# The q and k loads as one single tile, two pairs and fourteen threes, with squares by operand and another order around the scores

**Profile.** The page is one execution under the profiler, slowest core; times in us unless marked ns, Lnnn a source line. Parts: engine busy times, 40 slices in busy tenths (PEclk is TensorE's granted clock), DMA queues, the critical chain, the costliest instruction groups (busy, mean ns, idle before and its releaser), DMA issues.

```text
span 1019.7 us, 13197 instructions
## 1 busy us (share of the span) xinstructions
PE 1014.8 (100%) x4608; PEld 858.5 (84%) x4608; DVE 724.4 (71%) x1195; ACT 675.8 (66%) x1189; POOL 31.4 (3%) x38
## 2 busy tenths in 40 slices
PE   9999999999999999999999999999999999999998
PEld 8888888888888888888888888888888888888887
DVE  6999766667667666666558677867777777777665
ACT  7898877777777777777666556555555556555454
POOL 5700000000000000000000000000000000000000
PEclk9999999999999999999999999999999999999999
DMA  9800121140130131125361001002002002000001
GB/s 364 315 21 22 33 81 48 51 137 32 67 137 31 68 121 49 68 77 190 114 210 63 1 25 58 1 1 80 1 1 81 1 1 82 1 1 35 6 0 42
DMA packets 33874, 69.27 MB, mean 68 GB/s; under 512 B 2832, under 2 KB 18704, under 8 KB 33808
## 3 DMA queue, kind: packets, MB, share of 16 engines
q1 hardware_dynamic: 33232, 67.25, 18.9%
q10 hardware_dynamic: 576, 1.18, 0.3%
HBM read 44.56 MB, written 23.86 MB: 67 GB/s over the span
## 4 chain that ended last, share of the span: by engine, by line
PE 99%; DMA 0%; ACT 0%; ACTq 0%; issue 0%
PE psum L537 32%; PE psum L539 32%; PE psum L538 32%; PE psum L544 3%; DMA qk<-in_k 0%; PE psum L589 0%; ACT out_buf L1022 0%; PE psum L600 0%; ACTq L740 0%; PE psum L591 0%
## 5 line engine op out<-in xcount | busy, mean ns | idle before, releaser
L885 ACT ACTIVATE g_hi<-g 128x496 fp32r<-128x496 f32 (+1 forms) x384 | 237.7, 619 | 200.1 <-DVE g L1196 76.3
L1186 DVE TENSOR_TENSOR g_lo<-g,g_hi 128x496 fp32r<-128x496 f32 (+1 forms) x384 | 260.2, 678 | 137.7 <-ACT g_hi L885 135.4
L537 PE MATMUL psum<-g_hi,wout_hi 128*128 128x496 f32 (+1 forms) x768 | 295.4, 385 | 0.0
L539 PE MATMUL psum<-g_hi,wout_lo 128*128 128x496 f32 (+1 forms) x768 | 295.4, 385 | 0.0
L538 PE MATMUL psum<-g_lo,wout_hi 128*128 128x496 f32 (+1 forms) x768 | 295.4, 385 | 0.0
L539 PE MATMUL psum<-xop_hi,win_lo 128*128 128x496 f32 (+1 forms) x672 | 258.5, 385 | 0.0
L537 PE MATMUL psum<-xop_hi,win_hi 128*128 128x496 f32 (+1 forms) x672 | 258.4, 385 | 0.0
L538 PE MATMUL psum<-xop_lo,win_hi 128*128 128x496 f32 (+1 forms) x672 | 258.4, 385 | 0.0
L537 PEld LDWEIGHTS psum<-g_hi,wout_hi 128*128 128x128 f32 x768 | 144.2, 188 | 26.6
L538 PEld LDWEIGHTS psum<-g_lo,wout_hi 128*128 128x128 f32 x768 | 144.2, 188 | 26.5
L539 PEld LDWEIGHTS psum<-g_hi,wout_lo 128*128 128x128 f32 x768 | 144.2, 188 | 26.5
(11 more groups left out here) (105 smaller groups left out, 694.4 us busy)
## 6 DMA issues: line engine op xcount, KB each, us to landing
up_parts<-park_up SPq DMA_DIRECT2D x8, 896.0 KB, 4.3
qk<-in_q SPq DMA_DIRECT2D x15, 384.0 KB, 9.4
qk<-in_k SPq DMA_DIRECT2D x13, 384.0 KB, 10.8
stage_o<-in_w_out SPq DMA_DIRECT2D x16, 256.0 KB, 3.4
down_parts<-park_down SPq DMA_DIRECT2D x8, 512.0 KB, 2.9
raw<-in_vT SPq DMA_DIRECT2D x8, 496.0 KB, 4.8
x_tiles<-out_buf SPq DMA_DIRECT2D x8, 496.0 KB, 2.9
raw<-x_tiles SPq DMA_DIRECT2D x8, 496.0 KB, 4.2
```

The lines of the kernel that those rows point to most:

```text
L537: pe.matmul(out, a_hi, b_hi, start=start and i == 0, stop=False, **more)
L539: last = pe.matmul(out, a_lo, b_hi, start=False, stop=stop and i == len(operands) - 1, **more)
L885: act.activation(g_hi[:, tile, 0:W], g[:, tile, 0:W], ACT.Copy).then_inc(g_hi_made[tile], 1)
L1186: dve.tensor_tensor(g_lo[:, tile, 0:W], g[:, tile, 0:W], g_hi[:, tile, 0:W].bitcast(F32), ALU.subtract).then_inc(g_split[tile], 1)
```

**Timings so far.**

| | before |
|---|---|
| device time, median of 3 runs | 1021.64 us (1021.59 to 1022.3) |
| span of the profiled execution | 1019.7 us |
| PE busy | 1014.8 us (100%) |
| VectorE busy | 724.4 us (71%) |
| ScalarE busy | 675.8 us (66%) |
| GpSimd busy | 31.4 us (3%) |
| PE's share of the chain of work that ended last | 99% |
| granted TensorE clock, mean | 1.000 |
| moved by DMA in the first of 40 slices (25.5 us each) | 364 GB/s |

**Computes.**

```python
qn = q / (np.linalg.norm(q, axis=1, keepdims=True) + 1e-06)   # over the 6016 tokens
kn = k / (np.linalg.norm(k, axis=1, keepdims=True) + 1e-06)
s = kn.transpose(0, 2, 1) @ qn / tau                            # 256 x 256
a = exp(s - s.max(-1)); a /= a.sum(-1) + 1e-09
x = v @ a
r = np.maximum(x @ w_in, 0.0); x = (r * r) @ w_out              # first MLP
h = x @ w_in2; y = np.maximum(0.01 * h, h) @ w_out2             # second MLP
```

**Change tried.** The tiles come as chunks of 1, 2, 2 and then fourteen times 3 tiles. The second edge tile, which the kernel before loaded behind its third chunk, is gone, and the tiles from the third full chunk on lie in chunks of the same borders as before with numbers higher by two. Each of q and k has its own semaphore per slot. ScalarE squares one operand of a chunk at a time, up to 768 columns, into one of three places of two PSUM banks; VectorE adds each into a sum of three tiles' width per operand, cleared at the start, and reduces q's to one tile's width before PE sums it over the partitions. For k PE does this with six small products instead of two. The sums stand before the first and second tile of their chunk and not before its third. VectorE makes the low part of the first two weight chunks in halves: one before the norms, one between the first scores and the first numerators, two between those and the second scores.

```diff
-EDGES = 2
-MAIN_CHUNKS = (0, 1, 2, 4, 3, 5, 7, 6, 9, 11, 8, 10)
-TAIL_CHUNKS = (13, 14, 12)
-SPLIT_CHUNKS = (3, 6, 8, 10, 12)
+SIZES = (1, 2, 2) + (3,) * 14
+MAIN_CHUNKS = (0, 1, 2, 3, 4, 6, 5, 7, 9, 8, 11, 13, 10, 12)
+TAIL_CHUNKS = (15, 16, 14)
+SPLIT_CHUNKS = (5, 8, 10, 12, 14)
 SPLIT_PLACES = (2, 0, 1, 3, 2)
-CAST_BY_ACT = 8
-EARLY_CHUNKS = 2
-EDGES_AFTER = 2
-SQ_BANKS = 6
+CAST_BY_ACT = 10
+EARLY_CHUNKS = 3
+SQ_PLACES = 3
 WARM_UP = 6
+Q_SUMS_AT = 0
+K_SUMS_AT = 1
...
-        sq_sum = at("sq_sum", [P, 2, 2, C], F32, o_xh0 + 49152)
-        edge = at("edge", [P, EDGES, 2, C], F32, o_xh0 + 55296)
+        sq_sum = at("sq_sum", [P, 2, QK_TILES, C], F32, o_xh0 + 49152)
+        first_tile = at("first_tile", [P, 2, 1, C], F32, o_xh0 + 55296)
...
-        sq = [banks[i].rearrange("p (i c) -> p i c", i=2) for i in range(SQ_BANKS)]
-        k_sums = banks[2][:, 0:2 * CB].rearrange("p (b two) -> p b two", two=2)
-        q_sums = banks[3][:, 0:C]
+        def sq_place(n):
+            i = 2 * (n % SQ_PLACES)
+            return psum[:, i:i + 2, :].rearrange("p a c -> p (a c)")
+        k_sums = banks[3][:, 0:2 * CB].rearrange("p (b two) -> p b two", two=2)
+        q_sums = banks[2][:, 0:C]
...
+        def slot_of(c):
+            return (c - 1) % QK_SLOTS if c > 0 else QK_SLOTS
+        def tiles_of(c):
+            return qk[:, slot_of(c), :, 0:SIZES[c], :] if c > 0 else first_tile[:, :, :, :]
+        def chunk_tokens(c):
+            return bass.ds(sum(SIZES[0:c]), SIZES[c])
+        def wait_loaded(engine, c, i):
+            engine.wait_ge((q_loaded, k_loaded)[i][slot_of(c)], 16 * (max(c - 1, 0) // QK_SLOTS + 1))
...
-            def chunk_tokens(c):
-                return bass.ds(EDGES + c * QK_TILES, QK_TILES)
-            def load_chunk(c):
-                if c >= QK_SLOTS:
+            for c in range(EARLY_CHUNKS):
+                sp.dma_start(tiles_of(c)[:, 0, :, :], q_t[:, chunk_tokens(c), :]).then_inc(q_loaded[slot_of(c)], 16)
+            for c in range(EARLY_CHUNKS, QK_CHUNKS):
+                if c > QK_SLOTS:
                     wait_taken(sp, c - QK_SLOTS)
-                    sp.wait_ge(squared, square_of(c - QK_SLOTS, QK_TILES - 1) + 1)
+                    sp.wait_ge(squared, square_of(c - QK_SLOTS, 1) + 1)
                 for i, src in enumerate((q_t, k_t)):
-                    sp.dma_start(qk[:, c % QK_SLOTS, i, :, :], src[:, chunk_tokens(c), :]
-                                 ).then_inc(qk_loaded[c % QK_SLOTS], 16)
-            sp.dma_start(edge[:, 0, 0, :], q_t[:, 0, :]).then_inc(edge_loaded[0], 16)
-            for c in range(EARLY_CHUNKS):
-                sp.dma_start(qk[:, c, 0, :, :], q_t[:, chunk_tokens(c), :]).then_inc(qk_loaded[c], 16)
-            for c in range(EARLY_CHUNKS, QK_CHUNKS):
-                load_chunk(c)
-                if c == EDGES_AFTER:
-                    for i, src in enumerate((q_t, k_t)):
-                        sp.dma_start(edge[:, 1, i, :], src[:, 1, :]).then_inc(edge_loaded[1], 16)
+                    sp.dma_start(tiles_of(c)[:, i, :, :], src[:, chunk_tokens(c), :]
+                                 ).then_inc((q_loaded, k_loaded)[i][slot_of(c)], 16)
...
-            pool.wait_ge(normed, 3)
+            pool.wait_ge(normed, 5)
             pool.tensor_tensor(raw_row(0, T1), raw_row(0, B12), raw_row(0, B11), ALU.subtract).then_inc(x0_sums[T1], 1)
             pool.wait_ge(x0_sums[T1], 1)
             pool.tensor_tensor(raw_row(0, T2), raw_row(0, B22), raw_row(0, T1), ALU.subtract).then_inc(x0_sums[T2], 1)
-            pool.wait_ge(w_split, 2)
+            pool.wait_ge(w_split, 3)
             pool.tensor_tensor(raw_row(0, T3), raw_row(0, B22), raw_row(0, B12), ALU.subtract).then_inc(x0_sums[T3], 1)
-            pool.wait_ge(w_split, 4)
+            pool.wait_ge(w_split, 5)
...
-                    if c == TAIL_CHUNKS[-2] and t == QK_TILES - 1:
+                    if c == TAIL_CHUNKS[-2] and t == Q_SUMS_AT:
                         pe.wait_ge(constants, 1)
-                        pe.wait_ge(chunk_added, TILES - 1)
-                        pe.matmul(q_sums, ones[:, :], sq_sum[:, 0, 0, :], start=True, stop=True).then_inc(q_sums_ready, 1)
+                        pe.wait_ge(q_totalled, 1)
+                        pe.matmul(q_sums, ones[:, :], q_total[:, :], start=True, stop=True).then_inc(q_sums_ready, 1)
+                    if c == TAIL_CHUNKS[-2] and t == K_SUMS_AT:
+                        pe.wait_ge(squares_added, 2 * QK_CHUNKS)
                         for b in range(CB):
-                            total = pe.matmul(k_sums[:, b, :], sq_sum[:, 0, 1, b * P:(b + 1) * P], ones[:, 0:2],
-                                              start=True, stop=True)
+                            for part in range(QK_TILES):
+                                total = pe.matmul(k_sums[:, b, :], sq_sum[:, 1, part, b * P:(b + 1) * P], ones[:, 0:2],
+                                                  start=part == 0, stop=part == QK_TILES - 1)
...
-                pe.wait_ge(w_split, f + 1 if f == 0 else f + 2)
+                pe.wait_ge(w_split, 2 * f + 2 if f < 2 else f + 3)
...
-            def square_tile(m, held):
-                if m < 2:
-                    place = sq_sum[:, m, :, :]
-                else:
-                    place = sq[m % SQ_BANKS]
-                    if m >= 2 + SQ_BANKS:
-                        act.wait_ge(chunk_added, m - 1 - SQ_BANKS)
-                act.activation(place, held, ACT.Square).then_inc(squared, 1)
             for c in range(QK_CHUNKS):
-                slot = c % QK_SLOTS
-                act.wait_ge(qk_loaded[slot], 32 * (c // QK_SLOTS + 1))
                 if c == CAST_BY_ACT:
                     high = qk_hi[SPLIT_CHUNKS.index(c)]
+                    wait_loaded(act, c, 0)
+                    wait_loaded(act, c, 1)
                     for t in range(QK_TILES):
-                        act.activation(high[:, :, t, :], qk[:, slot, :, t, :], ACT.Copy).then_inc(act_hi, 1)
-                for t in range(QK_TILES):
-                    square_tile(square_of(c, t), qk[:, slot, :, t, :])
-                if c == EDGES_AFTER:
-                    for t in range(EDGES):
-                        act.wait_ge(edge_loaded[t], 32)
-                        square_tile(square_of(c, QK_TILES + t), edge[:, t, :, :])
+                        act.activation(high[:, :, t, :], tiles_of(c)[:, :, t, :], ACT.Copy).then_inc(act_hi, 1)
+                for i in range(2):
+                    m = square_of(c, i)
+                    wait_loaded(act, c, i)
+                    if m >= SQ_PLACES:
+                        act.wait_ge(squares_added, m - SQ_PLACES + 1)
+                    act.activation(squares_of(c, i), tiles_of(c)[:, i, :, :], ACT.Square).then_inc(squared, 1)
...
             weights_hi(0)
-            weights_hi(1)
             act.wait_ge(q_sums_ready, 1)
             act.activation(q_norm[:, :], q_sums, ACT.Sqrt).then_inc(q_rooted, 1)
             act.wait_ge(k_sums_ready, 1)
             act.activation(k_norm[:, :], k_sums[:, :, 0], ACT.Sqrt).then_inc(k_rooted, 1)
             act.activation(warm[:, 1:2], ones[:, 0:1], ACT.Exp)
+            weights_hi(1)
             x_high(0, 0)
             weights_hi(2)
...
-            for m in range(2, TILES):
+            dve.memset(sq_sum[:, :, :, :], 0.0).then_inc(sums_cleared, 1)
+            def add_squares(c, i):
+                m = square_of(c, i)
+                total = sq_sum[:, i, 0:SIZES[c], :]
                 dve.wait_ge(squared, m + 1)
-                if m > 3:
-                    dve.wait_ge(chunk_added, m - 3)
-                half, added = sq_sum[:, m % 2, :, :], sq[m % SQ_BANKS]
-                dve.tensor_tensor(added if m == TILES - 2 else half, half, added, ALU.add).then_inc(chunk_added, 1)
-            dve.wait_ge(chunk_added, TILES - 2)
-            dve.tensor_tensor(sq_sum[:, 0, :, :], sq_sum[:, 0, :, :], sq[(TILES - 2) % SQ_BANKS],
-                              ALU.add).then_inc(chunk_added, 1)
+                if m >= 2:
+                    dve.wait_ge(squares_added, m - 1)
+                else:
+                    dve.wait_ge(sums_cleared, 1)
+                dve.tensor_tensor(total, total, squares_of(c, i), ALU.add).then_inc(squares_added, 1)
+            for c in range(QK_CHUNKS - 1):
+                for i in range(2):
+                    add_squares(c, i)
+            add_squares(QK_CHUNKS - 1, 0)
+            dve.wait_ge(squares_added, square_of(QK_CHUNKS - 1, 0) + 1)
+            dve.tensor_reduce(q_total[:, :], sq_sum[:, 0, :, :].rearrange("p t c -> p c t"), AX_X,
+                              ALU.add).then_inc(q_totalled, 1)
+            add_squares(QK_CHUNKS - 1, 1)
...
-            weights_lo(0)
+            weights_lo_half(0, 0)
             dve.wait_ge(tau_loaded, 16)
             dve.tensor_scalar(tau_neg[:, :], tau_c[:, :], -1.0, None, ALU.mult).then_inc(normed, 1)
             dve.wait_ge(q_rooted, 1)
...
```

(66 more changed lines are left out.)

7 lines of the change are left out of this document (3 added, 4 removed).

**Estimate beforehand.** PE, busy 1014.8 of 1019.7 us, was taken as the bound. 1021.64 us less 0.5 (start), plus 0.7 (six products) and 0.7 (order) gave 1022.5; possible slack made it 1022.2 us, range 1020.6 to 1023.8 us.

**After the run.** About level: a run takes 0.29% more time than it did.

| | before | after |
|---|---|---|
| device time, median | 1021.62 us (7 runs, 1021.58 to 1022.43) | 1024.62 us (7 runs, lowest 1024.29) |
| ratio | | 1.0029, 95% interval 1.0018 to 1.0039 |
| span of the profiled execution | 1019.7 us | 1022.8 us |
| PE busy | 1014.8 us | 1016.2 us |
| VectorE, ScalarE busy | 724.4, 675.8 us | 727.7, 674.1 us |

The change made the kernel 3.0 us slower, where 0.6 us had been forecast; a slowdown of over 0.2%, which is what came (0.29%), had been given a chance of 0.09. One of the seven executions took 1129.99 us at a mean granted clock of 0.851, and the comparison leaves it out.

A forecast was written before the change was run, and what follows sets the result against it.

The forecast's parts named there:

- the first 55 us: Start of the kernel: the change can act only through PE's idle time and PE's own work there.
- the new order around the scores: Behind the scores: two weight halves push the second scores back, 0.5 us stall at the fold and 0.2 us at the transposes.
- PE's wait at the fold: Fold on PE: the second weight half ends later than the fold's second unit wants it, 0.5 us of stall.
- called the two even: Before the first exponentials: earlier norms and the second weight chunk's cast on ScalarE cancel; the 0.23 us idle stays.
- the gain of the start: Second chunk, two tiles instead of three: 256 KB less take about 0.7 us, of which 0.5 us count as gained.
- 0.59 us for the first tile: Start of PE: the first tile is done in 0.59 us, before 0.94 us idle for the next chunk's k half.
- counted bytes at a fixed rate: First loads: 256 KB less, at the profile's 364 GB/s in the first slice, take about 0.7 us.
- The six products: k's sums on PE: six small products instead of two; four more cost about 0.7 us.
- wider squares and additions: ScalarE and VectorE: they relieve these engines, which are not on the path; no time counted.

**Why the prediction was wrong.**

The change made the kernel 3.0 us slower (1024.62 against 1021.62 us). The forecast was 1022.2 us with a range up to 1023.8 us. Its direction and its place, the first 55 us, were right; two terms of its sum failed.

**The main cause is the new order around the scores, and its price was mis-sized.** The forecast took 0.7 us for it: two weight halves on VectorE between the first numerators and the second scores, with 0.5 us of PE's wait at the fold (the products that multiply the exponentials into the first MLP's weights) and 0.2 us at the second transposes. With the old order put back, and all else as changed, the kernel took 1022.96 us, so the order cost 1.66 us. The time between PE's first and second transposes (of the exponentials of each half) went from 4.28 us before to 5.50 us with the change and back to 4.22 us. The forecast followed only VectorE, and put the wait in the wrong place: in the changed kernel PE did not idle at the fold, and 1.04 us at the second transposes. There the second scores were made at 47.74 us, but the exponentials stood in ScalarE's queue behind a cast that waited for a difference on GpSimd, and this difference had a gate on VectorE's weight halves that the new order moved from about 43.9 to 47.3 us. The exponentials ran at 50.06 us only. With the gate one step earlier the kernel took 1024.12 us, and with the exponentials ahead of that cast 1023.80 us; each frees a part and then meets VectorE's halves, which is the part that the forecast had seen. A further 0.2 us is at the first transposes: the moved cast of a weight chunk holds the first exponentials on ScalarE. The forecast had set this against the earlier sums and called the two even; with that cast alone put back the stretch from q's sum to the first transposes was 0.21 us shorter.

**The step that failed outright is the gain of the start.** The forecast said that a chunk of two tiles in place of three gives back 0.5 us of PE's 0.94 us idle. It lost 0.5 to 0.6 us instead: with one, three and one tiles first, the kernel took 1024.02 us against 1024.62, and with the old order also put back 1022.48 against 1022.96. Each difference is smaller than its interval, but they agree, and so do the load rates. The chunk did land earlier (PE began on it at 5.42 us and not 5.69), and its hole shrank from 0.94 to 0.46 us, but PE is bound by the load stream longer than that hole shows. In the kernel before, PE turned to the chunk of tiles 14 to 16 at 14.53 us, and ScalarE, which waits for the same k load, went on at 14.51 us: the load landed just as PE came, with no slack, so a timeline of PE without a hole hid a limit. In the changed kernel ScalarE got it at 15.21 us and PE at 15.32, after 0.47 us idle. From 2 to 10 us the stream moved 356 GB/s, and 378 to 383 GB/s wherever three tiles came second. The forecast counted bytes at a fixed rate, but the rate changed with the sizes of the first loads. (It also read 0.59 us for the first tile; the view began in its middle, and the tile's four products took 1.18 us. The sum does not use this.)

**The six products were sized nearly right.** The forecast had 0.7 us for summing k over the partitions with six small products in place of two. Tripling the products in the kernel before took it to 1022.48 us, 0.96 us more than the kernel before on that chip (1021.52); taking four away from the kernel with the start and the order repaired gained 0.75 us (1022.48 to 1021.73).

**The sum closes.** 0.5 to 0.6 us for the loads, 1.66 us for the order and 0.75 to 0.96 us for the products are 2.9 to 3.2 us, and 3.0 us were measured. With intervals of some 1.8 us each this closing is partly luck, but PE's own timeline adds up in the same way: of the 2.92 us by which the first product of the MLPs came later, 0.62 us lie before the sums, 1.02 us from there to the first transposes, 1.22 us from there to the second and 0.06 us behind them. With all three undone and the squares by operand kept, the time was 1021.73 us, the same as before (ratio 1.0003, interval 0.9995 to 1.0012). That wider squares and additions lie off the path was forecast, and holds. It is also why they brought nothing. That kernel left out two thirds of k's squares to be rid of four products; reducing k's sum on VectorE instead gave no gain in the changed kernel (1024.81 us). Together with the two repairs and q's reciprocal moved ahead it took 1023.12 us, but there the moved reciprocal also held GpSimd back. So no complete kernel of these runs beats the one before.

What stays open is why short first loads lower the rate. Too few bytes under way is one reading: with one, one and three tiles first (1025.79 us, against 1022.96 us with 1, 2, 2 in the same order) the DMA engines were only 0.71 busy from 4 to 5 us. But with 1, 2, 2 tiles they were busy nearly all the time at the lower rate, and the issues on SyncE's queue were stretched whenever the rate was low (up to 0.91 us with 1, 2, 2 tiles, up to 0.60 us with three tiles second). No run varied the issues alone.

**What to carry to other kernels.**

When work is moved between engines, follow the first instruction that needs it to the end of its own queue: a gate that looks harmless on GpSimd held a cast on ScalarE and with it exponentials that did not depend on either. A gate that counts steps, as GpSimd's on VectorE's norms, means another step as soon as the order changes. An idle time of zero in front of a load is no slack; compare when the data landed with when it was asked for, since a gain ahead of such a place is given back there. And try the parts of a change one by one: here none of the three parts gained anything in the time, and they cost 0.5 to 1.7 us each.

**What the runs showed of the hardware that was not expected.**

The same first products of PE ran at two speeds from one execution to the next, in kernels whose start was the same. The first tile took 1.18 us for four records in the profile before, and 2.07 us in the kernel before with six products for k, where single records of it lasted 634 to 794 ns (417 ns in the mean before). The timeline of PE there:

```profile
3.51 2.07 PE L544 MATMUL psum<-edge 128*128 128x256 f32 x4
6.06 9.81 PE L544 MATMUL psum<-qk 128*128 128x256 f32 x36 [0.47 <-DMA qk<-in_k]
```

Thirty-six records took 9.81 us, 8.04 us before, and the first three-pass product came at 18.98 us and not 17.04. In the kernel with three tiles first and the old order it came at 19.62 us, and four of its eleven times lie at 1023.6 to 1024.7 us above a median of 1022.48. A slow first tile alone cost nothing: in the kernel with two products of one part it took 2.04 us as well, hidden in the wait for the next chunk, and the first three-pass product came at 16.95 us.

The granted clock in the slow rows reads 1.00 throughout, the level of 2.4 GHz. But the same products, seen where the column does read 0.50, the level of 1.2 GHz (10 to 12 us of the kernel that begins with one, one and three tiles), lasted 634 ns in the median, and 379 ns in that kernel at a column of 1.00. The records of the slow starts last 634 ns too, with the very first longer, and those of the quick ones 379 ns. So the slow starts look like work at the lower level that the column does not show; why some executions start so stays open. In the Trainium skill, TensorE: Matmul & The Clock Gate, Part 1, section Seeing it yourself, the caveats warn that the trace's events on the clock have been unreliable on trn2; the rows here agree, with 634 ns at a column of 1.00. For reading such runs it means that PE's start has to be set apart, since up to 2 us of a single span can come from it.
